# Turning the attention output of batches 1 to 3 by DMA instead of on TensorE

**Profile.** The page is one execution under the profiler, slowest core; times in us unless marked ns, Lnnn a source line. Parts: engine busy times, 40 slices in busy tenths (PEclk is TensorE's granted clock), DMA queues, the critical chain, the costliest instruction groups (busy, mean ns, idle before and its releaser), DMA issues.

```text
span 652.3 us, 15313 instructions
## 1 busy us (share of the span) xinstructions
PE 637.2 (98%) x6254; PEld 611.8 (94%) x6254; DVE 343.9 (53%) x561; ACT 280.4 (43%) x572; POOL 256.2 (39%) x262
## 2 busy tenths in 40 slices
PE   9899999999999999999999999999999999999998
PEld 5778999999999999999999999998899999999997
DVE  7958774255564255564132277559655655463112
ACT  5755544234544234544233464547453544442000
POOL 6757852133323133323111747337534424432110
PEclk9999999999999999999999999999999999999999
DMA  9485212016103006101013415052514143320202
GB/s 320 141 322 196 94 47 85 2 32 234 48 3 129 2 32 234 48 3 38 1 37 105 151 61 169 25 146 49 131 39 123 41 105 73 82 71 19 73 0 73
DMA packets 47444, 58.50 MB, mean 90 GB/s; under 512 B 16784, under 2 KB 40848, under 8 KB 47376
## 3 DMA queue, kind: packets, MB, share of 16 engines
q1 hardware_dynamic: 47376, 57.54, 27.9%
HBM read 44.55 MB, written 9.44 MB: 83 GB/s over the span
## 4 chain that ended last, share of the span: by engine, by line
PE 91%; DVE 4%; issue 1%; ACT 1%; POOL 1%; DMA 1%; DVEq 0%; ACTq 0%
PE banks L782 24%; PE banks L812 23%; PE banks L1229 22%; PE banks L1114 5%; PE banks L1293 4%; PE banks L412 3%; PE banks L473 2%; PE banks L533 2%; PE banks L541 2%; PE banks L1621 1%; PE banks L727 1%; DVE whole L1160 1%; DMA stage<-w 1%; DVE cos_t L1166 1%; DVE tail L361 1%
## 5 line engine op out<-in xcount | busy, mean ns | idle before, releaser
L796 DVE SCALAR_TENSOR_TENSOR hidL<-banks,hidH 128x384 fp32r<-128x384 f32 x96 | 53.3, 555 | 104.5 <-ACT hidH L792 104.3
L782 PE MATMUL banks<-uH,w1H 128*128 128x384 f32 x288 | 100.5, 349 | 0.3 <-POOL w2L L238 0.3
L812 PE MATMUL banks<-hidH,w2H 128*128 128x384 f32 x288 | 96.8, 336 | 1.0 <-DVE u_t L754 0.5
L782 PE MATMUL banks<-uH,w1L 128*128 128x384 f32 x288 | 96.7, 336 | 0.0
L782 PE MATMUL banks<-uL,w1H 128*128 128x384 f32 x288 | 96.7, 336 | 0.0
L812 PE MATMUL banks<-hidH,w2L 128*128 128x384 f32 x288 | 96.6, 335 | 0.0
L812 PE MATMUL banks<-hidL,w2H 128*128 128x384 f32 x288 | 96.3, 334 | 0.0
L792 ACT ACTIVATE hidH<-banks 128x384 fp32r<-128x384 f32 x96 | 47.1, 490 | 77.6 <-PE banks L782 77.6
L398 POOL TENSOR_TENSOR k_end<-qka_sb,tail 112x384 f32<-112x384 f32 x32 | 30.7, 960 | 69.0 <-DVE tail L361 69.0
L782 PEld LDWEIGHTS banks<-uH,w1H 128*128 128x128 f32 x288 | 54.2, 188 | 2.5 <-POOL w2L L238 0.6
L812 PEld LDWEIGHTS banks<-hidH,w2H 128*128 128x128 f32 x288 | 54.1, 188 | 2.4 <-issue 1.7
(11 more groups left out here) (152 smaller groups left out, 1586.0 us busy)
## 6 DMA issues: line engine op xcount, KB each, us to landing
qka_sb<-qka SPq DMA_DIRECT2D x28, 582.5 KB, 6.5
v_sb<-v_nat SPq DMA_DIRECT2D x32, 144.0 KB, 6.0
stage<-w SPq DMA_DIRECT2D x6, 768.0 KB, 5.1
x_dram<-u_t SPq DMA_DIRECT2D x8, 576.0 KB, 3.5
x_f<-x_dram SPq DMA_DIRECT2D x24, 192.0 KB, 2.9
stage<-x_dram SPq DMA_DIRECT2D x8, 576.0 KB, 4.3
out_t<-stage SPq DMA_DIRECT2D x24, 192.0 KB, 1.9
stage<-tok_r_t SPq DMA_DIRECT2D x3, 768.0 KB, 4.4
```

The lines of the kernel that those rows point to most:

```text
L782: last = nc.tensor.matmul(ps[:, 0:HALF], w[:, f, P * k:P * (k + 1)], x[half][:, k, :], start=(k == 0 and i == 0), stop=(k == DM_TILES - 1 ...
L796: nc.vector.scalar_tensor_tensor(hidL[s % 2][:], hid_ps[s % 2][:, 0:HALF], 0.0, hidH[s % 2][:].bitcast(F32), ALU.max, ALU.subtract).then_i ...
L812: last = nc.tensor.matmul(acc[m][:, 0:HALF], w[:, f, P * m:P * (m + 1)], x[s % 2][:], start=(f == 0 and i == 0), stop=(f == F_TILES - 1 an ...
```

**Timings so far.**

| | before |
|---|---|
| time, median of 3 runs (lowest to highest) | 654.39 us (653.74 to 654.66) |
| the profiled execution: its own time, its span | 654.03 us, 652.3 us |
| mean granted TensorE clock over the span | 0.999 of full |
| PE, PEld busy | 637.2 us (98%), 611.8 us (94%) |
| DVE, ACT, POOL busy | 343.9 (53%), 280.4 (43%), 256.2 us (39%) |
| the chain that ended last | PE 91%, DVE 4%, all else 5%; L782 24%, L812 23%, L727 1% |
| DMA engines, q1 | 27.9% of 16 engines' span |
| DMA transposes (second mixer) | 18, median 2.8 us from issue to landing |

**Task.**

```python
# 4 batches, 8 heads, 768 positions, head size 48; model width 384; all float32
for t in range(S):                                   # gated linear attention
    state = alpha[:, :, t, :, None] * state + einsum('bhd,bhe->bhde', k[:, :, t], v[:, :, t])
    y[:, :, t] = einsum('bhd,bhde->bhe', q[:, :, t], state)
x = y.transpose(0, 2, 1, 3).reshape(B, S, H * D)
h = x.transpose(0, 2, 1) @ U @ V                     # low-rank token mix, rank 32
u = x + h.transpose(0, 2, 1)
x2 = u + maximum(u @ w_ch1, 0) @ w_ch2               # 384 -> 1536 -> 384
theta = x2 @ w_theta                                 # second mixer
y2 = w_tok_r @ (x2 * cos(theta)) + w_tok_i @ (x2 * sin(theta))
u2 = x2 + y2
out = u2 + maximum(u2 @ w_ch, 0)
```

**Patch.** For the batches 1 to 3 `lr_turn` isn't called any more. Instead ACT, in slots 13, 15, 16, 18, 19 and 21 of the batch before, writes each of the six tiles of `x_nat` as two 16-bit planes into a quarter of an idle `stage` buffer (`act_y_planes`); SP turns each by one DMA transpose into another quarter (`turn_y_planes`); and `act_lr_x` puts the halves together again into `x_t` from there, in place of its copy out of PSUM. It no longer waits for the low-rank product, so DVE does. The order on SP puts the six transposes behind the loads of the next batch but one and ahead of `store_x2` of the second half. Batch 0 keeps `lr_turn`. `pe_lr` no longer waits for `y_done`.

```diff
--- before.py
+++ after.py
@@ -135,6 +135,7 @@
             early_g_ready early_g_hi_done early_g_done g_ready g_hi_done g_done first_turned lr_ready x_t_done u_done uH_done uL_done
             h_ready hidH_done hidL_done acc_ready x2_done x2_out0 x2_out1
 xf_in0 xf_in1 xf_in2 xH_done xL_done xr_in0 xr_in1 xt_ready planes_done planes_in0 planes_in1 x_td_done
+            y_planes_done y_planes_in0 y_planes_in1 y_planes_in2 y_planes_in3 y_planes_in4 y_planes_in5
             th_ready turns_done whole_done r1_done r2_done angle_done sin_done abs_done cos_done zp_done
             zH_done zL_done t_ready u2_done u2H_done u2L_done c_ready fin_done out_done0 out_done1"""
         S = {n: sem(n) for n in names.split()}
@@ -181,6 +182,9 @@
         out_sb = [stage[i][:, 0:HALF] for i in range(2)]
         planes = [stage[1][:, MODEL * i:MODEL * (i + 1)].bitcast(U16) for i in (1, 2)]
         turned_planes = [x.bitcast(U16) for x in (stage[1][:, 3 * MODEL:], stage[2][:, 3 * MODEL:])]
+        thirds = [stage[i // 4][:, HALF * (i % 4):HALF * (i % 4 + 1)].bitcast(U16) for i in range(4 * LR_HALF)]
+        y_planes, turned_y = ([thirds[2 * LR_HALF * (i // LR_HALF) + i % LR_HALF + at] for i in range(2 * LR_HALF)]
+                              for at in (0, LR_HALF))
         x_res = [stage[2][:, 0:DM_TILES * HALF].rearrange("p (k n) -> p k n", k=DM_TILES),
                  stage[0][:, HALF:HIDDEN].rearrange("p (k n) -> p k n", k=DM_TILES)]
 
@@ -711,12 +715,10 @@
 
         def pe_lr(pe, b, half, m):
             L = 2 * LR_HALF * b + LR_HALF * half + m
-            X, Y = lr_banks(b, half, m)
-            if half == 0 and m == 0:
-                pe.wait_ge(S["y_done"], UNITS * (b + 1))
-            else:
+            if half or m:
                 pe.wait_ge(S["u_done"], L)
-            lr_turn(pe, b, half, m)
+            if first_batch(b):
+                lr_turn(pe, b, half, m)
             if half == 0 and m == 0:
                 pe.wait_ge(S["g_done"], b + 1)
             lr_product(pe, b, half, m)
@@ -735,20 +737,45 @@
         def act_lr_x(act, b, half, m):
             L = 2 * LR_HALF * b + LR_HALF * half + m
             i = (LR_HALF * half + m) % 2
-            if first_batch(b) and half == 0:
-                act.wait_ge(S["first_turned"], m + 1)
+            wait(act, S["u_done"], L - 1)
+            if first_batch(b):
+                if half == 0:
+                    act.wait_ge(S["first_turned"], m + 1)
+                else:
+                    act.wait_ge(S["lr_ready"], L + 1)
+                X, Y = lr_banks(b, half, m)
+                nc.scalar.activation(x_t[i][:], X[:, 0:HALF], ACT.Copy).then_inc(S["x_t_done"], 1)
             else:
-                act.wait_ge(S["lr_ready"], L + 1)
-            X, Y = lr_banks(b, half, m)
-            wait(act, S["u_done"], L - 1)
-            nc.scalar.activation(x_t[i][:], X[:, 0:HALF], ACT.Copy).then_inc(S["x_t_done"], 1)
+                j = LR_HALF * half + m
+                act.wait_ge(S[f"y_planes_in{j}"], 16 * b)
+                words = x_t[i][:].bitcast(U16).rearrange("p (x w) -> p w x", w=2)
+                nc.scalar.activation(words, turned_y[j].rearrange("p (w x) -> p w x", w=2), ACT.Copy
+                                     ).then_inc(S["x_t_done"], 1)
+
+        def act_y_planes(act, b, half, m):
+            j = LR_HALF * half + m
+            last_pair = (P * (m + 1) - 1) // PAIR_DIM
+            act.wait_ge(S["y_done"], UNITS * b + 2 * last_pair + half + 1)
+            act.wait_ge(S["partL_done"], PARTS * EARLY)
+            words = x_nat[:, CPH * half:CPH * (half + 1), P * m:P * (m + 1)].bitcast(U16)
+            nc.scalar.activation(y_planes[j].rearrange("p (w c x) -> p w c x", w=2, c=CPH),
+                                 words.rearrange("p c (x w) -> p w c x", w=2), ACT.Copy
+                                 ).then_inc(S["y_planes_done"], 1)
+
+        def turn_y_planes(sp, b, i):
+            half, m = Y_PLANES[i]
+            j = LR_HALF * half + m
+            sp.wait_ge(S["y_planes_done"], 2 * LR_HALF * (b - 1) + i + 1)
+            if not (isinstance(b, int) and b == 1):
+                sp.wait_ge(S["x_t_done"], 2 * LR_HALF * (b - 1) + j + 1)
+            sp.dma_start_transpose(turned_y[j].rearrange("p (x d) -> p x d", d=P), y_planes[j]
+                                   ).then_inc(S[f"y_planes_in{j}"], 16)
 
         def dve_lr(dve, b, half, m):
             L = 2 * LR_HALF * b + LR_HALF * half + m
             i = (LR_HALF * half + m) % 2
             dve.wait_ge(S["x_t_done"], L + 1)
-            if first_batch(b) and half == 0:
-                dve.wait_ge(S["lr_ready"], L + 1)
+            dve.wait_ge(S["lr_ready"], L + 1)
             X, Y = lr_banks(b, half, m)
             wait(dve, S[f"x2_out{half}"], 16 * b + START)
             nc.vector.tensor_tensor(u_t[half][:, m, :], x_t[i][:], Y[:, 0:HALF], ALU.add).then_inc(S["u_done"], 1)
@@ -830,6 +857,8 @@
         GROUPS = UNITS + 2
         G_SLOT = SLOTS - LR_HALF - 1
         LR_SLOT = SLOTS - LR_HALF
+        Y_PLANES = ((0, 0), (1, 0), (0, 1), (1, 1), (0, 2), (1, 2))
+        Y_PLANE_SLOTS = (13, 15, 16, 18, 19, 21)
 
 
 
@@ -945,6 +974,8 @@
                 if s >= LR_SLOT:
                     act_lr_x(act, nxt, 0, s - LR_SLOT)
                     act_lr_hi(act, nxt, 0, s - LR_SLOT)
+                if s in Y_PLANE_SLOTS:
+                    act_y_planes(act, nxt, *Y_PLANES[Y_PLANE_SLOTS.index(s)])
 
         def mlp_batch_dve(dve, b, nxt, after):
             lr1_slots = slots_of_lr1(b, nxt)
@@ -1053,6 +1084,8 @@
                     for u in range(AHEAD):
                         load_unit(sp, after, u)
                         load_v(sp, after, u)
+                for i in range(2 * LR_HALF):
+                    turn_y_planes(sp, nxt, i)
             else:
                 sp.wait_ge(S["uL_done"], 2 * LR_HALF * (b + 1))
                 for w in range(EARLY, TOK_R + 1):
```

**Forecast.** The prediction took TensorE, busy 98% of the span, to bound the kernel where the change acts: 654.4 us less 5.9 us of removed transposes gives 648.5 us, perhaps some tenths given back; range 647.4 to 651.0 us.

**After the run.** Run time went down by 0.95%.

The changed kernel took 647.96 us, the median of four runs (647.43 to 648.89), beside 654.37 us of the kernel before on the same chip: a ratio of 0.9905, with a 95% interval of 0.9888 to 0.9922. That is 6.4 us less by the medians, 6.2 us by the ratio.

The account below looks back on a forecast made before the run.

Parts of the forecast that it names:

- TensorE bounds this stretch, so what leaves it leaves the end time: Between hidden and down products: TensorE, busy 98% of the span, has no gap, so removed work shortens the kernel.
- 18 groups at 0.33 us, 5.9 us: Low-rank tiles, six in each of three batches: removing each tile's three transposes saves 0.33 us, 5.9 us in all.
- 21 us of new work on ScalarE don't reach TensorE: 18 tiles: 0.83 us separation plus 0.34 us more for the join than the copy; ScalarE, at 43%, absorbs it.
- The eviction after slot 16's separation: Slot 16: the separation fills 0.43 us of idle ScalarE time, so the eviction comes about 0.4 us late without delaying TensorE.
- the way to the other side: Rival: delayed evictions or joins waiting for late transposes put half of ScalarE's 21 us on TensorE, 659.0 us; slower given 0.04.
- The slack is about 3 us: At slot 16: TensorE needs the eviction's result only after nine hidden and nine down products, about 3 us later.
- the tightest place: Slot 16 on ScalarE: separation between a 0.71 us copy and an eviction with 0.43 us idle before it.
- The chain over the join gets shorter: From x_t over the addition to the next batch's first hidden products: shorter by the copy, as the join runs during products.
- The DMA transposes are in time: Between separation and use: 2.8 us transposes fit in four slots or more, over 12 us, with DMA engines mostly idle.

**Why the prediction was right.**

The main cause of the measured 6.4 us is the work that left TensorE: 54 transposes in 18 groups. With them left out of the kernel before, and nothing in their place, it took 647.8 us; with them put back into the changed kernel, beside the whole replacement, it took 653.8 us; the kernels before and after, in the same form with plain copies (each DMA transpose replaced by a DMA copy of the same bytes), took 653.9 and 647.6 us. All four were measured in this form. Whether ScalarE and the DMA did the replacement made no difference that can be measured.

- **TensorE bounds this stretch, so what leaves it leaves the end time.** Right. TensorE has no gap at these places before or after, and its waits for other engines in the multilayer part are the same three in both traces, 1.0 us in all.
- **18 groups at 0.33 us, 5.9 us.** Right as a mechanism, a little small. From the first eviction of batch 2 to that of batch 3, a stretch with six of the groups, it was 97.52 us before and 95.44 after, so a group was worth 2.08 / 6 = 0.347 us, or 6.2 us for 18. With every group made twice, the second cost 0.32 us. The rest of 0.02 us is in the neighbours: product and hidden products behind a group of transposes took 0.01 us longer each. That this comes of the change from transposes to products was not tested.
- **The rest, 0.2 us of the medians' 6.4.** It is inside the spread of the runs. In the profiled executions TensorE was held for 0.4 us at one attention group of batch 1 in the kernel before and not after, with nothing in the profile that it waited for. Among the traces of the experiments such holds came with the transposes and without them, so this one is not put down to the change.
- **21 us of new work on ScalarE don't reach TensorE.** Right in the total, off in the parts. A separation took 0.84 us, as estimated at 0.83; a join took 1.08 us, where 0.83 was estimated from an operation of the same size that reads the interleaved words and writes dense planes, while the join does the reverse. By durations that is 18 x (0.84 + 1.08 - 0.49) = 25.7 us; ScalarE's busy time rose by only 21.4 us. The likely reason is that its operations overlap in the trace, by 0.1 to 0.2 us each where they follow closely; so the total agrees only because the longer join and the overlap cancel. The eviction after slot 16's separation was foreseen 0.4 us late and came 0.1 us late, and nothing waited for it. Of the way to the other side, half of the 21 us reaching TensorE (659.0 us), nothing was seen.
- **The slack is about 3 us.** The prediction said that TensorE needs an eviction's result about 3 us later. This holds for slot 16, which it looked at (3.4 us in the trace after), and not for the low-rank slots: slots 21 and 22 had 2.0 and 1.8 us left, and slot 23, the last of the batch, only 0.45 us, as its down products follow with no hidden products in between. With the separations made three times (30 us more on ScalarE) the kernel took 650.8 us in place of 647.6. The losses seen in batch 2 were ahead of the matmuls with `U` (0.5 us) and from slot 21 on (0.7 us), where TensorE waited for the result of slot 23's eviction. The prediction called the tightest place by the idle time of ScalarE ahead of it; the place with the least time until TensorE needs the result was another one, at which it hadn't looked. With one separation per tile the 0.45 us were enough, and to that extent the number came out right by luck.
- **The chain over the join gets shorter.** Right, and worth nothing that can be measured. In batches 1 to 3 VectorE's addition is never shown waiting for the join. Where it waited for another engine, 11 times, it was for TensorE's low-rank product, its new last condition. Its idle time ahead of the additions fell from 20.6 to 9.8 us. But the kernel before, with its longer chain and with the transposes left out, was as fast to 0.2 us.
- **The DMA transposes are in time.** Right. They landed 2.8 us after issue in the median, 6.6 us at most, and none of the 18 joins is shown waiting for one. Plain copies of the same bytes landed in 2.2 us and the kernel took the same time, within the intervals.

The Trainium skill bears on two of these. "TensorE: Matmul & The Clock Gate", "Part 4: PE-mode transpose", gives about 275 ns for a 128x128 transpose of bf16 in a kernel. The trace agrees on the duration, 273 ns, here for fp32 data, but the transposes follow one another at 0.11 us each (six in a row took 0.66 us of the chain): the duration is no price where transposes follow each other closely. "Advanced Engine Details and Errata", "X-Bar Transpose (TRN2)", says that transpose DMAs are as fast as regular ones. In these runs they needed 2.8 us against 2.2 us from issue to landing for the same bytes, so by the measurement they are somewhat slower here, and it didn't matter.

**What to carry to other kernels.**

Where one engine is busy without gaps, price what leaves it by the distance between starts in the chain, not by the recorded duration: here groups recorded as three matmuls of 0.27 us each were worth 0.32 to 0.35 us a group. Work moved to other engines is free as long as it ends before the bounding engine asks, so look for the place with the least time between an eviction and its use, over all slots, and not for the place where the other engine is fullest. To learn what a replacement costs, leave the work out with nothing in its place, and put it back beside its replacement: the two tell the price of both.

**What the runs showed of the hardware.**

- An ACTIVATE on 768 16-bit elements per partition took 0.84 us when it read every second 16-bit word and wrote dense planes, and 1.08 us when it read dense planes and wrote every second word. A copy of the same 384 fp32 words from PSUM took 0.49 us.
- A DMA transpose of 192 KB between SBUF buffers landed after 2.8 us, a plain copy of the same planes after 2.2 us.
- In three of the eight traces TensorE stood still in batch 1, for nothing that the profile shows: 0.4 us in the kernel before, 0.65 us in it with plain copies, and 1.2 us, at two places, in the changed kernel with the separations made three times. What it is stays open. A hold is as large as the price of one or two groups of transposes, so single spans should not be compared more closely than that.
- Transposes of 128x128 fp32 blocks, recorded at 273 ns each, took 0.33 us of the chain for three and 0.66 us for six.
